# Delta rule with a feed-forward tail: reordered prologue loads, Gram operands loaded by chunk, late transposes of the inverse

**Profiler page.** One profiled execution on the slowest core, in us unless ns is written; L12 is line 12 of the kernel. 1 busy time (PEld: TensorE's weight loads), 2 busy tenths in 40 slices (PEclk: granted clock), 3 DMA queues, 4 the chain that ended last, 5 costly groups with the idle time before them and its releaser, 6 DMA issues.

```text
span 1181.7 us, 22178 instructions
## 1 busy us (share of the span) xinstructions
PE 1062.4 (90%) x9290; PEld 866.7 (73%) x9335; DVE 949.8 (80%) x1045; ACT 768.2 (65%) x1040; POOL 171.5 (15%) x328
## 2 busy tenths in 40 slices
PE   2187988999978899999999999889999999999997
PEld 2176867877766677777777777668888888888885
DVE  4774656466559999999999999999888788888785
ACT  2333554475557677786777778777676767667664
POOL 2068786764000000000000000000000000000000
PEclk9986889798989999999999999999999999999999
DMA  9615466343221010010100002131010101010000
GB/s 211 168 53 126 130 129 149 97 128 92 94 94 54 1 54 1 0 54 0 54 0 28 26 1 107 54 97 64 1 55 0 53 0 53 1 54 1 19 9 27
DMA packets 28569, 69.02 MB, mean 58 GB/s; under 512 B 3680, under 2 KB 11360, under 8 KB 28000
## 3 DMA queue, kind: packets, MB, share of 16 engines
q1 hardware_dynamic: 28224, 66.98, 20.3%
q10 hardware_dynamic: 256, 0.79, 0.3%
HBM read 53.60 MB, written 14.16 MB: 57 GB/s over the span
## 4 chain that ended last, share of the span: by engine, by line
DVE 34%; PE 33%; issue 3%; ACT 2%; DVEq 0%; ACTq 0%
PE o_ps L819 6%; PE o_ps L821 5%; PE o_ps L820 5%; PE h_ps L821 5%; PE h_ps L819 5%; PE h_ps L820 5%; DVE val L1004 5%; DVE val L1023 5%; DVE val L1036 5%; DVE g_lo L1042 5%; DVE den L996 5%; DVE den L1031 4%; DVE pa L1002 4%; PE h_ps L863 0%; ACT den L883 0%
## 5 line engine op out<-in xcount | busy, mean ns | idle before, releaser
L892 ACT ACTIVATE g_hi<-val 128x1024 fp32r<-128x1024 f32 x96 | 102.0, 1062 | 102.4 <-DVE val L1036 96.4
L819 PE MATMUL o_ps<-g_hi,w_hi_late 128*128 128x512 f32 x288 | 116.4, 404 | 22.1 <-DVE g_lo L1042 22.1
L1036 DVE SCALAR_TENSOR_TENSOR val<-den,val 128x1024 f32<-128x1024 f32 x96 | 117.7, 1226 | 10.7 <-DVE den L1031 0.5
L819 PE MATMUL o_ps<-g_hi,w_hi_early 128*128 128x512 f32 x288 | 114.0, 396 | 12.8 <-ACT stage L929 9.2
L1042 DVE SCALAR_TENSOR_TENSOR g_lo<-val,g_hi 128x1024 fp32r<-128x1024 f32 x96 | 117.6, 1225 | 1.6 <-ACT g_hi L892 1.5
L819 PE MATMUL h_ps<-x_hi,w_hi_early 128*128 128x512 f32 x288 | 113.0, 392 | 2.0 <-DVE val L1004 2.0
L819 PE MATMUL h_ps<-x_hi,w_hi_late 128*128 128x512 f32 x288 | 112.5, 391 | 1.6 <-DVE w_lo_late L87 1.6
L820 PE MATMUL o_ps<-g_lo,w_hi_late 128*128 128x512 f32 x288 | 113.8, 395 | 0.0
L821 PE MATMUL o_ps<-g_hi,w_lo_late 128*128 128x512 f32 x288 | 113.5, 394 | 0.0
L821 PE MATMUL o_ps<-g_hi,w_lo_early 128*128 128x512 f32 x288 | 112.8, 392 | 0.0
L820 PE MATMUL o_ps<-g_lo,w_hi_early 128*128 128x512 f32 x288 | 112.8, 392 | 0.0
(11 more groups left out here) (112 smaller groups left out, 2345.8 us busy)
## 6 DMA issues: line engine op xcount, KB each, us to landing
w_raw<-w SPq DMA_DIRECT2D x16, 768.0 KB, 5.4
kv_run<-kv_n SPq DMA_DIRECT2D x24, 384.0 KB, 4.8
x_raw<-x_dram SPq DMA_DIRECT2D x12, 768.0 KB, 5.6
kq_run<-kq_t SPq DMA_DIRECT2D x44, 192.0 KB, 3.6
kq_gram<-kq_t SPq DMA_DIRECT2D x10, 768.0 KB, 13.6
x_dram<-stage SPq DMA_DIRECT2D x24, 192.0 KB, 4.4
x_dram<-stage SPq DMA_DIRECT2D x6, 768.0 KB, 4.3
out<-stage SPq DMA_DIRECT2D x5, 768.0 KB, 4.1
```

Source lines behind the costliest of these rows:

```text
L819: nc.tensor.matmul(dst, hi, rhs_hi, start=first, stop=False)
L892: act_fn(g_hi[:, n % 2], val[:, n % 2], ACT.Copy, scale=-1.0).then_inc(g_hi_ready, 1)
L1036: dve_stt(val[:, e], den[:, e], 2.0, val[:, e], ALU.subtract, ALU.mult).then_inc(g_ready, 1)
```

**Old kernel.**

- median of three runs: 1186.69 us (1183.19, 1186.69, 1191.79)
- the profiled execution: 1183.53 us, span 1181.7 us
- mean granted TensorE clock: 0.961
- busy: PE, PEld, DVE, ACT, POOL: 90%, 73%, 80%, 65%, 15% of the span
- inverse 0 on DVE begins: 35.16 us
- first updates (DVE, L653): 65.71 us
- last state addition of the delta rule (DVE, L663): 329.73 us

**Computes.**

```python
k_n = k / (norm(k) + 1e-6)
for t in range(768):                       # per batch and head, state is 48 x 48
    y[t]  = q[t] @ state
    state = state + beta[t] * outer(k_n[t], v[t] - k_n[t] @ state)
x = y as 3072 x 384
h = x @ w_in;  g = (a0 + a1 h + a2 h^2 + a3 h^3) / (1 + |b0||h| + |b1|h^2 + 1e-6)
x = g @ w_out
h = x @ w_in2; x = (h * tanh(softplus(h))) @ w_out2
```

**Patch.** The loads of the Gram operands go chunk by chunk, in 4 KB rows with one semaphore per chunk, and those for tile 0's last two chunks go ahead of beta and the masks. The queue of SyncE waits for the Gram fills of tile 0 before it goes on to the first v and norm loads. TensorE runs 20 dummy matmuls (EARLY) at the start. ScalarE loads its table first. The sums of the norms of tile 2, which stood ahead of inverse 0 on VectorE, and its roots move into step (0, 0), and its weights and Gram work one step later (fill = s - 1 in tile 0). The two transposes of the next inverse, in steps 5 and 6 before, now both come in step 6, and for tile 0 in step 7. In front of tile 1, TensorE waits for inverse 1 and runs 12 dummy matmuls. The GpSimd program is the same in both kernels.

```diff
@@ -24,7 +24,8 @@
 RING = 3
 TURNS = 2
 BANK = 512
-BURST = 13
+BURST = 12
+EARLY = 20
 WARM = 2
 TOK = B * CT * C
 DM = HEADS * D
@@ -154,7 +155,7 @@
         early_banks = [gram_bank[:], ks_ps[:, 0], ks_ps[:, 1], hz_bank[:]] + [bank[:] for bank in st_bank + y_bank]
 
         masks_loaded, beta_loaded = sem("masks_loaded"), sem("beta_loaded")
-        kq_gram_loaded = sem("kq_gram_loaded")
+        kq_gram_loaded = [sem(f"kq_gram_loaded{c}") for c in range(CT)]
         k_norm_loaded = [sem(f"k_norm_loaded{i}") for i in range(RING)]
         kq_loaded = [sem(f"kq_loaded{c}") for c in range(CT)]
         kv_loaded = [sem(f"kv_loaded{c}") for c in range(CT)]
@@ -226,12 +227,13 @@
 
         @block.sync
         def _(sp):
-            def load_gram(j):
+            def load_gram(j, c):
                 if j >= 2:
-                    sp.wait_ge(gram_done, 4 * j)
+                    sp.wait_ge(gram_done, 4 * (j - 1) + 2 * (c // 2) + 2)
+                n = 2 * G2 * V * B * C
                 for r in range(HALVES):
-                    sp.dma_start(kq_gram[rows(r)].rearrange("p c a s t -> p (c a s t)"),
-                                 kq_t[j, r]).then_inc(kq_gram_loaded, 16)
+                    sp.dma_start(kq_gram[rows(r), c].rearrange("p a s t -> p (a s t)"),
+                                 kq_t[j, r][:, c * n:(c + 1) * n]).then_inc(kq_gram_loaded[c], 16)
 
             def load_norm(j):
                 if j >= RING:
@@ -261,20 +263,23 @@
                                  ).then_inc(hand.y_stored[cp], 16)
 
             load_norm(0)
+            for c in range(2, CT):
+                load_kq(sp, 0, c)
             sp.dma_start(beta[:], beta_n.rearrange("t p n -> p t n")).then_inc(beta_loaded, 16)
             sp.dma_start(upper[:], consts[:, 0:C]).then_inc(masks_loaded, 16)
             sp.dma_start(blk_mask[:], consts[:, C:C + B]).then_inc(masks_loaded, 16)
-            for c in range(2, CT):
-                load_kq(sp, 0, c)
             load_norm(1)
-            load_gram(1)
+            for c in range(CT):
+                load_gram(1, c)
+            sp.wait_ge(gram_done, 4)
             for c in range(2):
                 load_kv(0, c)
             load_norm(2)
             load_norm(3)
             for c in range(2, CT):
                 load_kv(0, c)
-            load_gram(2)
+            for c in range(CT):
+                load_gram(2, c)
             for i in range(2):
                 w.load(sp, w1, i)
             for tau in range(T):
@@ -286,8 +291,9 @@
                         load_run(tau + 1, c)
                     if c == 0 and tau + 4 < T:
                         load_norm(tau + 4)
-                    if c == 1 and tau + 3 < T:
-                        load_gram(tau + 3)
+                    if c in (1, 2) and tau + 3 < T:
+                        for c2 in range(2 * c - 2, 2 * c):
+                            load_gram(tau + 3, c2)
                     if c % 2 == 1:
                         store_y(tau, c // 2)
                 if tau == 2:
@@ -333,8 +339,9 @@
                 if j == 0 and r == 0:
                     for c2 in range(2):
                         pe.wait_ge(kq_loaded[2 * cp + c2], 32)
-                if j and f == 0:
-                    pe.wait_ge(kq_gram_loaded, 32 * j)
+                if j and r == 0:
+                    for c2 in range(2):
+                        pe.wait_ge(kq_gram_loaded[2 * cp + c2], 32 * j)
                 if j >= 2:
 
                     pe.wait_ge(gram_used, 4 * j + f)
@@ -411,10 +418,11 @@
                                             start=False, stop=True, skip_group_check=True)
                 last.then_inc(y_done, 1)
 
+            pe.wait_ge(zeroed, 1)
+            keep_warm(EARLY)
             for j in range(2):
                 for f in range(4):
                     gram_fill(j, f)
-            pe.wait_ge(zeroed, 1)
             pe.wait_ge(gram_used, 4)
             by_event()
             k_state(0, 0, 0)
@@ -423,23 +431,30 @@
             for tau in range(T):
                 for s in range(NQ):
                     c, g = s // G2, s % G2
-                    gram = tau + 2 < T and s < 4
+                    fill = s - (1 if tau == 0 else 0)
+                    gram = tau + 2 < T and 0 <= fill < 4
                     if (tau, s) == (0, 0):
                         keep_warm(BURST)
+                    elif (tau, s) == (1, 0):
+                        pe.wait_ge(gram_used, 4 * (tau + 2))
+                        pe.wait_ge(inv_ready, 1)
+                        by_event()
+                        keep_warm(BURST)
+                    elif gram:
+                        pe.wait_ge(gram_used, 4 * (tau + 2) + fill)
+                        keep_warm(WARM)
+                    solve(tau, c, g)
+                    if (tau, s) == (0, 0):
+                        pe.wait_ge(gram_used, 8)
                     if gram:
-                        if (tau, s) != (0, 0):
-                            pe.wait_ge(gram_used, 4 * (tau + 2) + s)
-                            keep_warm(WARM)
-                    solve(tau, c, g)
-                    if gram:
-                        gram_fill(tau + 2, s)
+                        gram_fill(tau + 2, fill)
                     q_state(tau, c, g)
                     if s + 1 < NQ:
                         k_state(tau, (s + 1) // G2, (s + 1) % G2)
                     elif tau + 1 < T:
                         k_state(tau + 1, 0, 0)
                     if not gram:
-                        if tau + 2 < T and s == 4:
+                        if tau + 2 < T and fill == 4:
                             pe.wait_ge(gram_used, 4 * (tau + 2) + 4)
                         keep_warm(WARM)
                     update(tau, c, g)
@@ -504,6 +519,7 @@
             act.sem_inc(y_copied, 1)
             for cp in range(2):
                 act.sem_inc(hand.y_stored[cp], 32)
+            nc.scalar.preload_act_table_set("sqrt_and_others")
             for c in range(2):
                 load_kq(act, 0, c)
             squares(0)
@@ -511,7 +527,6 @@
             squares(1)
             roots(1)
             squares(2)
-            roots(2)
             squares(3)
             act.wait_ge(masks_loaded, 32)
             spread_p(0, 0)
@@ -527,6 +542,8 @@
                     copy_y(tau, c, 0)
                     if c == CT - 1 and tau + 1 < T:
                         spread_x(tau + 1, 0)
+                    if (tau, c) == (0, 0):
+                        roots(2)
                     copy_y(tau, c, 1)
                     if c + 2 < CT:
                         spread_p(tau, c + 2)
@@ -678,14 +695,13 @@
             scale_gram(0, 3)
             turn_n(0, 0, half_k)
             turn_n(0, half_k, C)
-            sums(2, 0, CG)
             dve.wait_ge(inv_blank, 2)
             dve.wait_ge(n_turned_ready, TURNS)
             substitute(dve, dve_tt, 0, 1, dve_step, 0)
             turn_x(0, 0, half_k)
             turn_x(0, half_k, C)
+            residual(0, 0, 0)
             spread_w(0)
-            residual(0, 0, 0)
             for f in range(4):
                 scale_gram(1, f)
             turn_n(1, 0, half_k)
@@ -699,29 +715,31 @@
                         residual(tau, (s + 1) // G2, (s + 1) % G2)
                     elif tau + 1 < T:
                         residual(tau + 1, 0, 0)
+                    fill = s - (1 if tau == 0 else 0)
+                    if (tau, s) == (0, 1):
+                        root_inverse(2)
+                    if fill == 0 and tau + 2 < T:
+                        weights(tau + 2)
+                    if tau + 2 < T and 0 <= fill < 4:
+                        scale_gram(tau + 2, fill)
+                    add_state(tau, c, g)
                     if (tau, s) == (0, 0):
-                        root_inverse(2)
-                    if s == 0 and tau + 2 < T:
-                        weights(tau + 2)
-                    if tau + 2 < T and s < 4:
-                        scale_gram(tau + 2, s)
-                    add_state(tau, c, g)
-                    if s == 1 and tau + 3 < T:
+                        sums(2, 0, CG)
+                    if fill == 1 and tau + 3 < T:
                         sums(tau + 3, 0, half_n)
-                    if s == 2 and tau + 3 < T:
+                    if fill == 2 and tau + 3 < T:
                         sums(tau + 3, half_n, CG)
-                    if s == 3 and tau + 2 < T:
+                    if fill == 3 and tau + 2 < T:
                         turn_n(tau + 2, 0, half_k)
-                    if s == 4 and tau + 2 < T:
+                    if fill == 4 and tau + 2 < T:
                         turn_n(tau + 2, half_k, C)
-                    if s == 5 and tau + 1 < T:
-                        turn_x(tau + 1, 0, half_k)
-                    if s == 6 and tau + 1 < T:
-                        turn_x(tau + 1, half_k, C)
                     if s == 7 and tau + 3 < T:
                         root_inverse(tau + 3)
```

(3 more changed lines are left out.)

**Predicted.** Where the change acts, the prediction took the kernel for a serial chain, not a full engine. Terms -8.1 - 0.5 - 3.1 - 3.5 + 2 + 1 = -12.2 us took 1186.7 to 1174.5 us, range 1164 to 1184.

**Outcome.** Run time went down by 1.3%.

The ratio of the changed kernel to the kernel before is 0.9871, with a 95% interval of 0.9839 to 0.9903: about 15 us faster. The medians of 19 runs of each are 1176.88 us (1161.42 to 1191.50) and 1185.99 us. Forecast were 1174.5 us and 12.2 us less.

A forecast was written before the change was run, and what follows sets the result against it.

The forecast's parts named there:

- The step on the prologue: Before inverse 0: tile 2's norm reduction moves behind the first step, so inverse 0 and first steps come 8.1 us earlier.
- The step on the loads: In the prologue: earlier load of the last two chunks may give about another 0.5 us.
- The step on the border: End of tile 0: -3.1 us wait, -3.5 us clock, +2 us bare transposes, +1 us joined transposes in later tiles.
- the wait for inverse 1: Step 5 of tile 0: VectorE's 3.13 us wait for GpSimd goes, as both transposes move to step 7: -3.1 us.
- 3.5 us for the clock: End of tile 0: dummy matmuls bridge the gap, saving half of the 7.5 us that half clock can cost at most.
- the bare transposes: Border to tile 1: two transposes (2.3 us) and the spreading now stand bare, plus 2 us.
- the joined transposes: In later tiles, joining the two transposes costs perhaps 1 us in all.
- The strongest way to the other side: Shifted loop: three more half-clock stretches, up to 7.5 us each, make 1197 us; slower was given 0.07.

**Why the prediction was right in direction and size, and where its steps missed.**

**Main cause.** In the kernel before, VectorE had everything for inverse 0 at 27.1 us and waited 6.4 us for the squares of tile 2's norms, which nothing needed before the steps had begun, then reduced them for 1.75 us. The change moves this reduction into step 0. That move alone, with all else as before (tile 0's Gram work for tile 2 goes one step later with it), made the kernel 11.6 us faster (standard error 2.1; ratio 0.9896, 0.9845 to 0.9947), and the changed kernel with this move taken back was as slow as before (ratio 1.0002, 0.9967 to 1.0037). Everything else in the change is worth nothing that these runs can measure: 1.2 us by either comparison, once for and once against it, with standard errors of 2.8 and 1.7.

**The sum came out by luck.** Forecast were 12.2 us and 12.8 came, but by other terms: 7.3 us of the start instead of 8.1, nothing that shows of the 0.5 for the loads and the 3.6 for the border, and in their place about 5 us that the prediction had nowhere.

**The step on the prologue: right in place and size.** It said that inverse 0, the first steps and GpSimd's inverse 1 would come 8.1 us earlier. Moved alone, the norms gave 8.05 us at the start of inverse 0 and 8.1 us at the first updates. The changed kernel has 7.3 us at both, and GpSimd begins inverse 1 there at 58.63 us, before the change at 65.92.

**The step on the loads: wrong in sign, small.** The earlier load of tile 0's last two chunks was put at minus 0.5 us. The turned Gram matrices were ready 0.7 us later instead (27.79 against 27.08 us). Beta now lands behind those chunks, with 3.82 us of waiting, but the wait that ends last on VectorE is for the last Gram fill of tile 0 (2.16 us, 1.35 us before), and that fill starts later in spite of its operands: at 17.80 us, against 15.71. In both kernels TensorE stands idle in the middle of that fill, 6.2 us before and 4.8 us after, for nothing that the profile shows:

```profile
PE hz_bank L354 <- issue: 4.8, 1, 4.8
```

(That is a row of the waits of TensorE in the changed kernel.) In each kernel one packet of the instruction queue falls into this idle time: it starts between 19.6 and 20.0 us and takes 1.7 us before the change, starts between 20.5 and 21.0 us and takes 1.2 us after it, and the fill goes on 1 to 2 us behind its end, at 22.95 and 23.18 us. The Trainium skill, "Runtime: NRT & Kernel Launch", section "Instruction fetch mechanics", says that each sequencer fetches its own next block of instructions through a DMA queue of its own, and that this is mostly hidden. A fetch held up behind the data loads would fit the kernel before, with a DMA share of 0.92 from 18 to 23 us; it fits the changed kernel less well, with 0.72 and hardly a packet in the last us. No run took this apart; it stays a guess.

**The step on the border: mis-sized.** It counted minus 3.1 us for the wait for inverse 1, minus 3.5 us for the clock, plus 2 us for the bare transposes and plus 1 us for joining them later, together minus 3.6 us. With tile 0's transposes back in steps 5 and 6 and no dummy matmuls in front of tile 1, but the later tiles' transposes still joined, the changed kernel took 0.7 us less than as it stands (standard error 2.7). The first three terms, minus 4.6 us by the forecast, are thus plus 0.7, about two standard errors off; the 1 us for the joined transposes was not measured by itself. Two terms were mis-sized. The wait became another one: TensorE stood 2.86 us for the spread inverse. And the half clock only moved: it was 0.50 from 110 to 122 us in spite of 12 dummy matmuls that ran from 100.4 to 103.2 us, ahead of that wait. Dropping only those matmuls gave a median of 1174.78 us, against 1176.88 with them.

**What the prediction left out, and what made its sum come out right all the same.** It took a us at the start for a us at the end. An earlier start seems to be worth more than itself. A plain delay in front of inverse 0, made of five memsets, put the first updates 9.7 us later, moved no work and cost 13.7 us (standard error 3.0): that shows what a late start costs, but its surplus of 4 us is little more than one standard error. The gain of 12.8 us (2.2) stands beside 7.3 us at the first updates. By the profiles the rest is the clock in the steps. Let the time lost to the clock be the sum over short stretches of length times one minus the granted clock. In the eight profiles, of seven different kernels, the feed-forward stage takes 851.8 to 853.2 us, and the steps of the delta rule take 230.7 to 233.3 us plus 0.85 times the lost time, which is 29 to 48 us; the 0.85 is a factor fitted to these profiles. So the kernels do not differ in their steps by more than 3 us, except by the clock. A run's mean granted clock gives its lost time in all; the table takes from it what the kernel's profile reports as lost ahead of the steps, where a low clock costs little:

| | first updates (profile) | lost in all, mean of runs | less lost ahead of the steps | mean time |
|---|---|---|---|---|
| kernel before (lost: 40 of its 59 runs) | 65.7 us | 52.1 +- 0.9 us | 52.1 us | 1188.0 +- 0.8 us |
| changed, tile 2's norms back in front of inverse 0 | 68.4 us | 77.1 +- 1.7 us | 49.8 us | 1189.2 +- 1.5 us |
| changed, with the five memsets as a delay | 68.1 us | 77.8 +- 2.3 us | 52.2 us | 1188.9 +- 2.2 us |
| changed kernel | 58.4 us | 67.9 +- 2.4 us | 45.7 us | 1175.2 +- 2.0 us |
| before, with tile 2's norms moved alone | 57.6 us | 45.9 +- 1.9 us | 45.9 us | 1176.4 +- 2.0 us |
| changed, with the border to tile 1 as before | 59.2 us | 69.7 +- 2.0 us | 47.5 us | 1174.5 +- 1.7 us |
| changed, without the 12 dummy matmuls | 58.9 us | 70.4 +- 5.9 us | 48.2 us | 1178.0 +- 5.1 us |

From before to after, 7.3 us at the first updates plus 0.85 x (52.1 - 45.7) = 5.4 us of clock make 12.7 us; 12.8 were measured, with a standard error that makes so close a match luck too. The three kernels that start late lose 50 to 52 us, the four that start early 46 to 48. The difference between the changed kernel and the one with the delay, 6.5 us, is about two of its standard errors. That a later start costs clock is therefore made likely by the group and by the delay, which changed nothing else, and is not shown by any one pair; by what path it does so (the longer idle time of TensorE ahead of the steps, or how the steps fall against GpSimd's inverses and the loads) is not settled.

The Trainium skill, "TensorE: Matmul & The Clock Gate", section "Terms", puts the price of a throttled stretch at its length times one minus the share of the clock. The 0.85 fitted here is below that full price; that VectorE and the waits have their share of the chain would account for it, but no run shows this. The section "What's actually happening" of the same page says that the number of matmuls at the low clock varies between runs of one kernel; in the changed kernel the time scatters by 30 us between runs, and goes with the mean granted clock (1161.42 us at 0.954, 1191.50 us at 0.928), which agrees in kind.

**The strongest way to the other side did not happen.** Three more stretches at half clock in the shifted loop were feared. The time lost in the steps went down, from 52.1 to 45.7 us by the table, not up.

**What to carry to other kernels.**

Read the prologue of a chain by asking of each wait whether its result is needed there: a reduction for two tiles ahead, placed in program order in front of the first serial section, cost 8 us for nothing. A us at the start of a serial stage need not be worth just one us at the end, if the granted clock in the stage changes with it; a plain delay shows the exchange rate, given enough runs (here 9.7 us for 13.7, standard error 3.0). Rescheduling a wait of 2 to 3 us from one engine to another is not a gain until the end shows it, and with a scatter of 30 us between runs 12 runs can't show it.

**What the runs showed of the hardware.**

- A granted clock of 1.00 that is reported ahead of the first change can be wrong. In the kernel with tile 2's norms moved alone, the 12 dummy matmuls in front of the steps took 5.28 us, 0.44 us each, at a reported 1.00. In the changed kernel 11 of the same matmuls took 4.90 us there, 0.45 us each, at 0.50, and 12 at the end of tile 0 took 2.76 us, 0.23 us each, at 1.00. The rows stand in this order:

```profile
50.55 5.28 PE L354 MATMUL gram_bank<-idle 128*128 128x512 bf16 x12 [10.50 <-DVE inv L203]
51.75 4.90 PE L360 MATMUL gram_bank<-idle 128*128 128x512 bf16 x11 [15.61 <-DVE inv L203]
100.44 2.76 PE L360 MATMUL gram_bank<-idle 128*128 128x512 bf16 x12
```

- So the kernel before, which reports 1.00 up to 71 us although TensorE is nearly idle from 41 to 59 us (0.02 us busy of 18), need not have had that clock. With 20 dummy matmuls at the very start the report is 0.64 from 10 to 20 us and 0.50 from 20 us until the steps begin. Those matmuls did not hold the clock up.

```profile
0.00:10.00 10.00, 6.87 (x20) 2.48 (x20) 2.19 (x3) 2.77 (x2) 6.11 (x10) 1.00 0.80 188
10.00:20.00 10.00, 4.56 (x201) 4.35 (x202) 5.47 (x14) 1.71 (x2) 0.00 (x0) 0.64 1.07 253
20.00:27.00 7.00, 3.02 (x127) 2.78 (x127) 4.57 (x15) 0.23 (x1) 0.00 (x0) 0.50 0.37 94
```

- So a mean granted clock of a whole run can't be compared between these kernels: the changed kernel has 0.943 and is faster than the kernel before with 0.961, since 22 us of its lost time lie ahead of the steps, where the kernel before has nothing reported.
- A chain of dependent memsets on VectorE costs 0.39 us more per operation than its 1.34 us: one starts every 1.72 us.
